# Attention by query parts of 256 and 320 tokens, dense layers per part, unrolled engines, expert rows turned two tiles ahead

## The diff under test

A slot is still one tile of one head, but a batch is now 36 slots: first the queries 0 to 255 of all four head pairs (4 slots a pair, 16 slots), then the queries 256 to 575 (5 slots a pair, 20 slots). Each part of the queries is a dense chunk of its own, of 256 and 320 tokens. The `a` and `b` products of chunk 0 may begin at slot 28 of the same batch, and its units are laid over slots 28 to 45; those of chunk 1 lie in the slots 9 to 28 of the next batch, by the costs that `dense_plan` gives to each unit. The keys of all four pairs are kept turned in k_hi and k_lo for a batch (x 4 in place of x 2), and the first batch turns them in its first slots. The dense weights are split in 24 pieces in place of 32, one per slot from slot 2. The dense output goes out in five tiles a batch of up to 128 rows, in place of six of 96, and the routing tables have 20 columns in place of 24. The ring of b_sb has 3 places in place of 4, and `under` has one place in place of two. Every engine runs unrolled code: the loop over the halves 3 to 6 is gone. In the expert stage the rows of tile t+2 are transposed after the h transposes of tile t, with xgT_hi and xgT_lo doubled.

```diff
-Y_FROM, AB_FROM = 3, 9
 TURNS = 5
-def mlp_schedule(slots, n_ff, n_d, n_tok):
+HEADS_FIRST, HEADS_REST = 4, 5
+A_FROM, B_FROM = 28, 9
+def dense_plan(slots, n_ff, n_d, sizes, posts):
     plan = [[] for _ in range(slots)]
-    late = slots - AB_FROM
-    for f in range(late, n_ff):
-        plan[(f - late) * Y_FROM // (n_ff - late)].append(("ab", f))
-    work = [(d, f) for d in range(n_d) for f in range(n_ff)]
-    y_slots = AB_FROM - Y_FROM
-    for s in range(y_slots):
-        share = work[len(work) * s // y_slots:len(work) * (s + 1) // y_slots]
-        for d in range(n_d):
-            fs = [f for dd, f in share if dd == d]
-            if fs:
-                plan[Y_FROM + s].append(("y", d, fs[0], fs[-1] + 1))
-    for f in range(late):
-        plan[AB_FROM + f].append(("ab", f))
-    for t in range(n_tok):
-        plan[AB_FROM + 2 * t].append(("post", t))
+    def laid(first, length, items):
+        total, at = sum(cost for _, cost in items), 0.0
+        for unit, cost in items:
+            s = (first + int((at + cost / 2) / total * length)) % slots
+            at += cost
+            last = plan[s][-1] if plan[s] else None
+            if unit[0] == "y" and last and last[:3] == unit[:3]:
+                plan[s][-1] = last[:4] + (unit[4],)
+            else:
+                plan[s].append(unit)
+    for c, first, length in ((0, A_FROM, slots + B_FROM - A_FROM), (1, B_FROM, A_FROM - B_FROM)):
+        half = 0.156 + 0.005 * sizes[c]
+        items, waiting = [], [("post", 1 - c, t) for t in range(posts[1 - c])]
+        for f in range(n_ff):
+            items += [(("a", c, f), half), (("b", c, f), half)]
+            if f % 2 and waiting:
+                items.append((waiting.pop(0), 0.95))
+        items += [(("y", c, d, f, f + 1), 0.00169 * sizes[c]) for d in range(n_d) for f in range(n_ff)]
+        laid(first, length, items)
...
-    PAIRS = B * H // 2
-    TILES = 2 * MAIN + 1
-    SLOTS = 2 * TILES
-    HALVES = PAIRS // 2
+    PAIRS = H // 2
+    UNITS = 2 * PAIRS
+    SLOTS = PAIRS * (HEADS_FIRST + HEADS_REST)
+    SIZES = (2 * P, 2 * P + REST)
-    TP = 96
-    TPC = CH // TP
-    RT = N // TP
+    POSTS = (2, 3)
+    RT = B * sum(POSTS)
+    TP = P
...
-    PIECE = FF // 4
-    PIECES = 2 * KD * 4
-    FIRST_SPLIT = 4
+    YOUNG = [u for units in PLAN[A_FROM:] for u in units if u[0] in ("a", "b") and u[1] == 0]
+    PIECE = FF // 3
+    PIECES = 2 * KD * 3
+    FIRST_SPLIT = 2
...
-        B_RING = 4
-        b_sb = sb1("b_sb", [P, B_RING, CH])
-        hT = sb1("hT", [P, KF, CH])
+        x_hi = sb1("x_hi", [P, KD, WIDEST], F32R)
+        x_lo = sb1("x_lo", [P, KD, WIDEST], F32R)
+        B_RING = 3
+        b_sb = sb1("b_sb", [P, B_RING, WIDEST])
+        hT = sb1("hT", [P, KF, WIDEST])
...
-        k_hi = sb1("k_hi", [P, 2, S], F32R)
-        k_lo = sb1("k_lo", [P, 2, S], F32R)
+        qk_full = sb1("qk_full", [P, 2, WIDEST])
+        q_hi = sb1("q_hi", [P, 2 * HEADS_REST * P], F32R)
+        q_lo = sb1("q_lo", [P, 2 * HEADS_REST * P], F32R)
+        k_hi = sb1("k_hi", [P, PAIRS, S], F32R)
+        k_lo = sb1("k_lo", [P, PAIRS, S], F32R)
...
-        xgT_hi = sb("xgT_hi", [P, DM], F32R)
-        xgT_lo = sb("xgT_lo", [P, DM], F32R)
+        xgT_hi = sb("xgT_hi", [P, 2, DM], F32R)
+        xgT_lo = sb("xgT_lo", [P, 2, DM], F32R)
...
-        def halves(eng, body):
-            body(0, att=True, carry=False, more=True, ab=False, y=False)
-            body(1, att=True, carry=True, more=True, ab=False, y=False)
-            body(2, att=True, carry=True, more=True, ab=True, y=False)
-            with eng.Fori(3, HALVES - 1) as g:
-                body(g, att=True, carry=True, more=True, ab=True, y=True)
-            body(HALVES - 1, att=True, carry=True, more=False, ab=True, y=True)
-            body(HALVES, att=False, carry=True, more=False, ab=True, y=True)
-            body(HALVES + 1, att=False, carry=False, more=False, ab=True, y=True)
-            body(HALVES + 2, att=False, carry=False, more=False, ab=False, y=True)
...
+        Q_TURNS = {BEGIN[u] + 1: ("q", u + 1) for u in range(UNITS)}
+        K_AHEAD = {BEGIN[PAIRS + p] + 7 + i: ("k", PAIRS + p, i) for p in range(PAIRS - 1) for i in range(3)}
+        K_FOURTH = {2 + i: ("k", PAIRS - 1, i) for i in range(3)}
+        K_AT_FIRST = {s: ("k", p, i) for p in range(1, PAIRS)
+                      for i, s in enumerate((BEGIN[p - 1], BEGIN[p - 1] + 2, BEGIN[p - 1] + 3))}
...
+            def lower_x(chunk, c):
+                pool.wait_ge(x_high, chunk + 1)
+                pool.tensor_tensor(x_lo[:, :, 0:SIZES[c]], xT[:, :, FROM[c]:FROM[c] + SIZES[c]],
+                                   x_hi[:, :, 0:SIZES[c]].bitcast(F32), ALU.subtract).then_inc(x_low, 1)
...
+            def round_x(batch, c):
+                act.wait_ge(x_copied, batch * NX + (NX if c else NX_FIRST))
+                if c or batch:
+                    made(act, ("b", 1 - c, KF - 1), batch + 1 if c else batch)
+                act.copy(x_hi[:, :, 0:SIZES[c]], xT[:, :, FROM[c]:FROM[c] + SIZES[c]]).then_inc(x_high, 1)
...
+            def dense(unit, g):
+                kind, c, u = unit[:3]
+                size, chunk = SIZES[c], of_batch(unit, g)
+                if kind in "ab":
+                    if kind == "a" and u == 0:
+                        if g == 0:
                             pe.wait_ge(w_low, PIECES)
                             pe.wait_ge(wg_in, 16)
-                        pe.wait_ge(x_low, g - 2 + 1)
-                    for w, name in enumerate("ab"):
-                        bank = mlp_bank((name, u), g)
-                        n = 0
-                        for kk in range(KD):
-                            at = slice(u * P, (u + 1) * P)
-                            for ww, x in ((w_hi, x_hi), (w_hi, x_lo), (w_lo, x_hi)):
-                                ins = pe.matmul(bank[:, 0:CH], ww[:, w, kk, at], x[:, kk, :],
-                                                start=n == 0, stop=n == 3 * KD - 1)
-                                n += 1
-                        ins.then_inc(mlp_done, 1)
+                        pe.wait_ge(x_low, 2 * chunk + c + 1)
+                    w, bank, n = "ab".index(kind), mlp_bank(unit, g), 0
+                    for kk in range(KD):
+                        at = slice(u * P, (u + 1) * P)
+                        for ww, x in ((w_hi, x_hi), (w_hi, x_lo), (w_lo, x_hi)):
+                            ins = pe.matmul(bank[:, 0:size], ww[:, w, kk, at], x[:, kk, 0:size],
+                                            start=n == 0, stop=n == 3 * KD - 1)
+                            n += 1
...
-                product([sB[:, 0, :], sB[:, 1, :]], xgT_hi, xgT_lo, x2_low, t + 1, KD, at, F1).then_inc(h_done, 1)
-                if t + 1 < MT:
-                    turn_x(t + 1)
+                product([sB[:, 0, :], sB[:, 1, :]], xgT_hi[:, t % 2, :], xgT_lo[:, t % 2, :], x2_low, t + 1, KD, at, F1).then_inc(h_done, 1)
                 if t >= 1:
                     product_y(t - 1, last_at)
                 pe.wait_ge(h_copied, t + 1)
                 for f in range(KF1):
                     ins = pe.transpose(tB[:, f * P:(f + 1) * P], h[:, f * P:(f + 1) * P], ident[:, :])
                 ins.then_inc(h2_turned, 1)
+                if t + 2 < MT:
+                    turn_x(t + 2)
```

More of the change, by code:

```diff
@@ L246, in program @@
         mB = ps("mB", [P, 3, 512])
-        q_in, k_in, wg_in, ew_in = sem("q_in"), sem("k_in"), sem("wg_in"), sem("ew_in")
+        k_in, wg_in, ew_in = sem("k_in"), sem("wg_in"), sem("ew_in")
+        q_in = [sem(f"q_in{c}") for c in range(2)]
         v_in = [sem(f"v_in{j}") for j in range(2)]
@@ L304, in turning_at @@
-        def turning_at(s):
-            return GROUP_AT.index(s % TILES) if s % TILES in GROUP_AT else None
+        UNIT, TILE, BEGIN = [], [], []
+        for unit in range(UNITS):
+            BEGIN.append(len(UNIT))
+            tiles = range(HEADS_FIRST) if unit < PAIRS else range(HEADS_FIRST, HEADS_FIRST + HEADS_REST)
+            UNIT += [unit] * len(tiles)
+            TILE += tiles
+        MIXED = 2 * MAIN
+        LAST = [m for m in range(SLOTS) if TILE[m] % 2 or TILE[m] == MIXED]
+        NX = len(LAST)
@@ new lines, in program, with turning @@
+        NX_FIRST = LAST.index(BEGIN[PAIRS] - 1) + 1
+        Q_TURNS = {BEGIN[u] + 1: ("q", u + 1) for u in range(UNITS)}
[3 more added lines that the diff above has]
+                      for i, s in enumerate((BEGIN[p - 1], BEGIN[p - 1] + 2, BEGIN[p - 1] + 3))}
+        def turning(g, s):
+            if not 0 <= g < B:
+                return None
+            what = {**Q_TURNS, **K_AHEAD, **(K_AT_FIRST if g == 0 else K_FOURTH)}.get(s)
+            if what is None:
+                return None
+            ahead = what[1] // (UNITS if what[0] == "q" else PAIRS)
+            if g + ahead == B:
+                return None
+            return (what[0], g + ahead, what[1] % UNITS if what[0] == "q" else what[1] % PAIRS) + what[2:]
```

(252 more changed lines are left out.)

522 lines of the change are left out of this document (228 added, 294 removed).

## The computation

```python
def _attn_ref(q, k, v):                      # q, k, v: (4, 8, 576, 64) f32
    scores = scale * np.matmul(q, k.transpose(0, 1, 3, 2))
    kth = np.partition(scores, -32, axis=-1)[..., -32:-31]
    scores = np.where(scores >= kth, scores, -1000000000.0)
    attn = np.exp(scores - np.max(scores, axis=-1, keepdims=True))
    attn = attn / (np.sum(attn, axis=-1, keepdims=True) + 1e-09)
    return np.matmul(attn, v)

def _moe_ref(x, w_a, w_b, w_out):            # x: (2304, 512), w_a, w_b: (512, 1536)
    return (x @ w_a) * (x @ w_b) @ w_out

def _moe2_ref(x, w_gate, w1, w2):            # 8 experts, w1: (8, 512, 1024), w2: (8, 1024, 512)
    logits = x @ w_gate
    expert_idx = np.argmax(logits, axis=1)   # one expert per token
    gate_w = softmax(logits)[np.arange(N), expert_idx]
    for e in range(E):
        mask = expert_idx == e
        out[mask] = gate_w[mask, None] * (np.maximum(x[mask] @ w1[e], 0.0) @ w2[e])

x = attention output as (2304, 512), all 8 heads of a token side by side; then _moe_ref, then _moe2_ref
```

## Where the time went without the edit

| what | value |
|---|---|
| median of 3 runs | 1375.71 us |
| profiled execution, own time | 1369.34 us |
| its span | 1367.3 us |
| PE busy | 1228.0 us (90%) |
| DVE busy | 909.2 us (66%) |
| ACT busy | 712.9 us (52%) |
| POOL busy | 647.1 us (47%) |
| chain that ended last | PE 71%, issue 16%, DVE 7%, POOL 3% |

### Its profile

One profiled execution on the slowest core, in us unless ns is written; L12 is line 12 of the kernel. 1 busy time (PEld: TensorE's weight loads), 2 busy tenths in 40 slices (PEclk: granted clock), 3 DMA queues, 4 the chain that ended last, 5 costly groups with the idle time before them and its releaser, 6 DMA issues.

```text
span 1367.3 us, 26842 instructions
## 1 busy us (share of the span) xinstructions
PE 1228.0 (90%) x8576; PEld 1089.1 (80%) x8576; DVE 909.2 (66%) x2004; ACT 712.9 (52%) x1488; POOL 647.1 (47%) x616
## 2 busy tenths in 40 slices
PE   4665656999999999999999999999966999999998
PEld 3555555898998998998899899899855877777886
DVE  4999999999989998988989884000344133444500
ACT  3676676676766676676676665212102333333332
POOL 2555553553553453454444443111406467667733
PEclk9777787999999999999999999999977999999999
DMA  3122110212211211311301300206044144433200
GB/s 98 53 54 64 42 27 10 65 27 57 76 35 56 76 35 37 90 31 35 102 22 24 103 13 21 84 29 210 28 160 172 36 164 166 148 143 120 96 17 11
DMA packets 132564, 97.06 MB, mean 71 GB/s; under 512 B 61821, under 2 KB 115069, under 8 KB 132416
## 3 DMA queue, kind: packets, MB, share of 16 engines
q1 hardware_dynamic: 125728, 79.20, 19.2%
q0 software_dynamic: 4000, 11.28, 2.3%
q10 hardware_dynamic: 2688, 4.72, 1.1%
HBM read 85.74 MB, written 11.27 MB: 71 GB/s over the span
## 4 chain that ended last, share of the span: by engine, by line
PE 71%; issue 16%; DVE 7%; POOL 3%; ACT 2%; POOLq 0%; DMA 0%; SPq 0%; ACTq 0%; DVEq 0%
PE mB L1075 22%; PE mB L1087 14%; PE sB L1119 6%; PE oB L1142 5%; PE tB L1179 5%; PE mB L1221 4%; PE sB L1221 4%; PE sB L1226 3%; DVE work L727 3%; PE mB L1226 2%; POOL xg L622 2%; DVE top L715 1%; PE tB L1031 1%; PE mB L1095 1%; PE tB L1256 1%
## 5 line engine op out<-in xcount | busy, mean ns | idle before, releaser
L715 DVE MAX8 top<-work 128x8 f32<-128x576 f32 x432 | 305.1, 747 | 0.9
L553 POOL TENSOR_TENSOR score<-score,under 128x576 f32<-128x576 f32 x144 | 185.3, 1287 | 241.2 <-ACT under L902 240.7
L762 DVE CAST e_hi<-e_raw 128x4096 fp32r<-128x4096 f32 x16 | 48.9, 3059 | 283.0 <-SPq L518 134.0
L1075 PE MATMUL mB<-x_hi,w_hi 128*128 128x288 f32 x768 | 233.6, 304 | 1.0 <-ACT b_sb L960 1.0
L1075 PE MATMUL mB<-x_lo,w_hi 128*128 128x288 f32 x768 | 226.6, 295 | 0.0
L1075 PE MATMUL mB<-x_hi,w_lo 128*128 128x288 f32 x768 | 226.3, 295 | 0.0
L727 DVE MATCH_REPLACE8 work<-top,work 128x576 f32<-128x576 f32 x288 | 211.6, 742 | 0.0
L1087 PE MATMUL mB<-hT,wo 128*128 128x288 f32 x768 | 192.4, 406 | 0.0
L1087 PEld LDWEIGHTS mB<-hT,wo 128*128 128x128 f32 x768 | 143.1, 190 | 36.8 <-issue 0.2
L575 POOL TENSOR_TENSOR hT<-hT,b_sb 128x288 f32<-128x288 f32 x96 | 78.7, 820 | 175.1 <-ACT b_sb L960 173.0
L1179 PE MATMUL tB<-ident,score 128*128 128x128 f32 x720 | 117.7, 298 | 45.9 <-ACT score L944 40.9
(11 more groups left out here) (140 smaller groups left out, 2487.7 us busy)
## 6 DMA issues: line engine op xcount, KB each, us to landing
e_raw<-in_moe_w_dram SPq DMA_DIRECT2D x16, 2048.0 KB, 11.7
wo<-in_moe_w_out_dram SPq DMA_DIRECT2D x32, 768.0 KB, 4.4
rows_dram<-yrow ACTq DMA_DIRECT2D x24, 192.0 KB, 2.0
qraw<-in_q_dram SPq DMA_DIRECT2D x32, 128.0 KB, 2.2
kraw<-in_k_dram SPq DMA_DIRECT2D x32, 128.0 KB, 2.5
vsb<-in_v_dram SPq DMA_DIRECT2D x32, 128.0 KB, 2.5
hT<-in_moe_w_a_dram SPq DMA_DIRECT2D x16, 192.0 KB, 3.8
hT<-in_moe_w_b_dram SPq DMA_DIRECT2D x16, 192.0 KB, 2.6
```

The source lines that it names most:

```text
L553: pool.tensor_tensor(score[:, m % RING, 0:S], score[:, m % RING, 0:S], under[:, m % 2, :], ALU.subtract).then_inc(masked, 1)
L715: ins = dve.max(best8, src)
L1075: ins = pe.matmul(bank[:, 0:CH], ww[:, w, kk, at], x[:, kk, :], start=n == 0, stop=n == 3 * KD - 1)
```

## Measured

New time over old: 0.9619, so faster.

The changed kernel takes 1323.23 us, the median of 4 runs (1321.26 to 1323.7), against 1375.47 us before: ratio 0.9619, 95% interval 0.9591 to 0.9648, 52 us faster. The profiled execution of the kernel after took 1321.26 us, that of before 1369.34.

A forecast was written before the change was run, and what follows sets the result against it. VectorE was taken to bound attention until the dense products begin, TensorE from then on. 1375.7 - 42 (earlier dense work) - 4 (fewer row tiles) - 2 (routing) - 4 (expert stage) = 1324 us, range 1306 to 1350.

The forecast's parts named there:

- The first dense product comes 17 slots earlier, 87 us, of which 42 us are gained: Attention stage: start at slot 28, not 45, near 159 us; 55 us busy becomes about 45 at full clock, gain 42 us.
- The dense stage ends near 961 us: End of the dense stage: 1007.2 us before, less 46 us, with the amount of dense work staying the same.
- Nothing for the loop, since TensorE has no gaps in the looped stretch: Loop over the halves, now unrolled: no gain counted, as TensorE was seen without gaps there.
- Routing 2 us shorter: Routing stage: tables a sixth smaller, perhaps 2 us gained.
- Expert stage 4 us shorter: Expert stage: turning two tiles ahead removes the 4.7 us wait for lower rows and some unnamed gaps, 4 us.
- The forecast of the other side: All 144 slots: ScalarE and GpSimd tied closer to TensorE, 0.4 us more each, 58 us, about 1382 us; slower given 0.05.
- the output tiles, five a batch in place of six: Dense stage: four row tiles fewer, each some 1 us of small matmuls, 4 us gained.

## Review

### Why the prediction was right, and where its steps were off

The main cause of the 52 us is that TensorE gets dense work at 152.3 us of the span, not at 245.5. In those 93.20 us of the kernel before it was 61% busy (57.30 us) at a granted clock of 0.80, while VectorE was busy for 91.98 us, mostly with its searches; from then on TensorE was full. After the change it waits in a new place, for a load of w_out. With that one load issued one slot earlier, 802 matmuls start in those 93 us in place of 453. The 349 more are 43 us of work at the full rate of 1637 in 200 us, an estimate. Putting all dense work four slots later cost 11.2 us with that load early, 2.8 us a slot, in kernels of two chips. With the load as it was the four slots cost 16.2 us, but its waits were 1.5 us longer too. For the 17 slots of the change the first price makes an estimate of 48 us. Only four of the 17 slots were undone in a run.

The forecast was 1324 us, and 1323.2 us was measured. Point by point:

- *The first dense product comes 17 slots earlier, 87 us, of which 42 us are gained.* Right, and slightly small: it came 93 us earlier, and by the slot price the gain is some 48 us. The slot was taken as 5.1 us, the seven searches alone, and it was 5.5 us (93.2 over 17): in those 17 slots VectorE starts 233 instructions, nearly 14 a slot.
- *The dense stage ends near 961 us.* It ended at 966.7. The step that failed here: nothing was set down for new waits. A load of the third block of w_out stood in SyncE's queue behind q and v loads that wait for slot 5, landed late, and TensorE stood idle for 3.8 to 4.0 us in each of three batches. With that load issued one slot earlier, the kernel took 1305.4 us: the late load costs 17.9 us, as much as a third of the 52 us that were gained, and the dense stage ends at 947.5 us. The idle time is 11.7 us of it. The clock behind it is, by estimate, nearly all of the rest: in the 5 us after each of the three waits it was 0.57, 0.72 and 0.54 of full speed, against 1.00 without the waits, 5.9 us in all. The Trainium skill, page "TensorE: Matmul & The Clock Gate", section "HAM oscillation — how this bites in real kernels", says that a wait for a transfer can make the engine throttle, so that the work after it starts slow. By that rule each such wait costs more than its length; the trace agrees, with the 0.57.
- *Nothing for the loop, since TensorE has no gaps in the looped stretch.* Wrong. The kernel before with its loops written out and nothing else took 1364.9 us, 10.5 us less than the looped one on the same chip. The window from 700 to 800 us, on which this step rested, showed 100.00 us busy, but those from 500 to 700 show 98.55 and 98.66 of 100, a wait of 1.3 or 1.4 us in each. Three such waits, one at each turn of the loop, make 4 us in the profiled executions. The rest is in the medians: the looped kernel spread from 1367.6 to 1379.3 us while the unrolled one stayed within 1364.0 and 1366.0, and no trace shows where. On another chip the looped kernel took 1369.5 us (1368.5 to 1371.6), so the loop is worth 4 to 10.5 us. The Trainium skill, page "Advanced Engine Details and Errata", section "Control Flow Timing", gives about 108 ns for a compare-and-branch. The wait at one turn of the loop is 1.3 to 1.4 us here, more than ten times that; what else the turn holds is not shown.
- *Routing 2 us shorter.* With the expert rows one tile ahead it was 28.9 us against 30.8 before, which fits smaller tables, though they were not measured alone. But turning two tiles ahead put the second gather ahead of the first expert product, and routing took 33.9 us.
- *Expert stage 4 us shorter.* It was 10.4 us shorter in the trace. The forecast counted 4.7 us of waits for the lower part of the rows, from 1060 us on; from the first expert product at 1038 us they are 7.3 us, and all of them are gone. With the rows put back to one tile ahead the kernel took 1329.7 us, so the whole step is worth 6.4 us, the longer routing already taken off. That kernel's expert stage was 5.2 us longer than the one before the change, so part of the 6.4 us may be its own; the traces before and after differ by 7.3 us in routing and expert stage together.
- *The forecast of the other side, that tighter rings make each slot 0.4 us longer over 144 slots.* Not so: in the kernel with that load of w_out one slot earlier, the last scores start at 825.8 us against 823.7 before, although 43 us more work was done on TensorE before 245.5 us.

So the mechanism was right, but that the total came within 1 us was luck: the parts that were left out nearly cancel. These are the late load, 18 us lost, against the loops, up to 10.5 us, the larger price of a slot, some 6 us, and 2.4 us more from the expert rows than was set down. Without the late load the change would have gained 70 us on one chip (1375.4 to 1305.4), not 52. Not measured alone are the output tiles, five a batch in place of six, for which the forecast had 4 us.

### What to carry to other kernels

When one engine is full from some point on, price a new schedule by the work that moves into the time before that point: count the starts of the busy engine in the same window of both traces and divide by its rate when full. For four slots of delay this gave 9.0 us, where the dense stage moved by 11.5 us. Moving a stage earlier also moves its loads among other loads of the same queue; look in the issue rows for a load that stands behind one with a later wait, and price the idle time it makes together with the lower clock after it. A window without gaps says nothing on the windows beside it, so the stretch has to be read as a whole before a loop is set to nothing.

### What the runs showed that was not expected

- A wait of 3.8 to 4.0 us of TensorE in a full stretch cost about 6 us: 17.9 us for three of them, with two further waits of 1 us hardly changed.
- At each of the three turns back of a loop of four, TensorE stood idle for 1.3 to 1.4 us in an otherwise full stretch. On one chip the looped kernel spread over 12 us in 11 runs and the unrolled one over 2 in 8 runs. But on another chip the looped one spread over 3 us in 7 runs, and the unrolled kernel with its rows one tile ahead over 6 us in 4, so the spread is not shown to be the loop's.
- Leaving four slots of dense work out of the attention stage hardly brought its end forward, by 3.4 us (822.4 against 825.8), but lengthened what was left by 14.9 us.
